# Opening of a fused convolution and two-MLP kernel: both tap sums on GpSimd at once, four low weight parts moved to GpSimd, one ScalarE rounding moved up

**Profiler page.** How to read it: one execution, slowest core, us unless ns; L and a number is a source line. 1 busy time by engine, 2 the same in 40 slices (tenths; PEclk the granted TensorE clock), 3 DMA queues, 4 the chain that set the end, 5 groups by cost and what they waited for, 6 DMA issues and landing times.

```text
span 1119.9 us, 22859 instructions
## 1 busy us (share of the span) xinstructions
PE 1114.1 (99%) x9718; PEld 916.0 (82%) x9718; DVE 855.1 (76%) x773; ACT 691.9 (62%) x691; POOL 12.7 (1%) x29
## 2 busy tenths in 40 slices
PE   9999999999999999999999999999999999999998
PEld 6888888888888888888888888888888888888887
DVE  8999878776787778867778777787767877766655
ACT  7878755576655665566654666556656566665554
POOL 4000000000000000000000000000000000000000
PEclk9999999999999999999999999999999999999999
DMA  5022100100000000010000100001000000000000
GB/s 168 22 67 67 30 1 1 30 30 1 1 1 30 29 1 1 1 34 25 1 1 2 57 1 1 1 27 32 1 1 1 1 29 1 1 1 1 29 1 29
DMA packets 13044, 21.30 MB, mean 19 GB/s; under 512 B 1184, under 2 KB 5792, under 8 KB 12960
## 3 DMA queue, kind: packets, MB, share of 16 engines
q1 hardware_dynamic: 12880, 19.99, 5.9%
q0 software_dynamic: 64, 0.00, 0.0%
q10 hardware_dynamic: 16, 0.00, 0.0%
HBM read 13.70 MB, written 6.29 MB: 18 GB/s over the span
## 4 chain that ended last, share of the span: by engine, by line
PE 99%; DVE 1%; ACT 0%; issue 0%; ACTq 0%
PE h L913 31%; PE acc L1006 31%; PE acc_rem L1017 20%; PE h L926 15%; DVE mixed L725 0%; DVE mixed_rem L735 0%; PE acc L1035 0%; PE acc_rem L1038 0%; ACT L538 0%; PE acc L960 0%; PE acc L1096 0%; PE acc_rem L1096 0%; DVE x_lo L836 0%; PE h L1143 0%; ACTq L536 0%
## 5 line engine op out<-in xcount | busy, mean ns | idle before, releaser
L633 DVE SCALAR_TENSOR_TENSOR g<-r,per_row,h 128x1024 f32<-128x1024 f32 x128 | 161.9, 1278 | 94.2 <-ACT r L416 94.2
L439 ACT ACTIVATE g_hi<-g,per_row 128x1024 fp32r<-128x1024 f32 x127 | 146.4, 1153 | 114.3 <-PE acc_rem L1017 105.0
L413 ACT ACTIVATE r<-h,per_row 128x1024 f32<-128x1024 f32 x126 | 136.1, 1113 | 113.5 <-PE h L926 113.1
L416 ACT ACTIVATE r<-h 128x1024 f32<-128x1024 f32 x128 | 127.4, 1025 | 127.0 <-PE h L926 123.5
L913 PE MATMUL h<-x_rem,up_rem_hi 64*128 64x512 f32 x1016 | 197.8, 386 | 0.0
L1006 PE MATMUL acc<-g_lo,dn_hi 64*128 64x512 f32 x1012 | 197.0, 386 | 0.0
L1006 PE MATMUL acc<-g_hi,dn_hi 64*128 64x512 f32 x1012 | 197.0, 386 | 0.0
L1006 PE MATMUL acc<-g_hi,dn_lo 64*128 64x512 f32 x1012 | 197.0, 386 | 0.0
L1017 PE MATMUL acc_rem<-g_hi,dn_rem 64*128 64x512 f32 x1012 | 197.0, 386 | 0.0
L1017 PE MATMUL acc_rem<-g_lo,dn_rem 64*128 64x512 f32 x1012 | 197.0, 386 | 0.0
L657 DVE SCALAR_TENSOR_TENSOR g_lo<-g,per_row,g_hi 128x1024 fp32r<-128x1024 f32 x127 | 162.7, 1281 | 35.0 <-ACT g_hi L439 34.9
(11 more groups left out here) (184 smaller groups left out, 1377.4 us busy)
## 6 DMA issues: line engine op xcount, KB each, us to landing
xraw<-in_x SPq DMA_DIRECT2D x7, 518.0 KB, 4.3
out<-res SPq DMA_DIRECT2D x7, 512.0 KB, 3.2
stage<-in_moe_w_out SPq DMA_DIRECT2D x6, 384.0 KB, 3.4
xraw_rem<-in_x SPq DMA_DIRECT2D x14, 129.5 KB, 4.0
out<-shared SPq DMA_DIRECT2D x7, 256.0 KB, 3.4
stage<-in_moe_w_in SPq DMA_DIRECT2D x6, 256.0 KB, 4.7
stage<-in_moe_w_in SPq DMA_DIRECT2D x2, 512.0 KB, 5.1
xraw<-in_x SPq DMA_DIRECT2D x2, 256.0 KB, 2.8
```

The source lines that it names most:

```text
L413: nc.scalar.activation(r[k][:], h[k][:], ACT.Relu, scale=0.5, bias=half[:, 0:1]).then_inc(r_ready if two else relu_done[k], 1)
L416: nc.scalar.activation(r[k][:], h[k][:], ACT.Relu).then_inc(r_ready, 1)
L439: nc.scalar.activation(dst[:], g[k][:], ACT.Identity, bias=shift[:, 0:1]).then_inc(hi_ready, 1)
L633: nc.vector.scalar_tensor_tensor(g[k][:], r[k][:], scale[:, 0:1], h[k][:], ALU.mult, ALU.mult).then_inc(h_used, 1)
```

**Old kernel.**

| | before |
|---|---|
| time, median of 3 runs | 1122.02 us (1121.99 to 1122.08) |
| profiled execution's own time | 1122.05 us |
| its span | 1119.9 us |
| TensorE busy | 1114.1 us (99%) |
| VectorE busy | 855.1 us (76%) |
| ScalarE busy | 691.9 us (62%) |
| GpSimd busy | 12.7 us (1%), 29 instructions |
| chain that ended last | TensorE 99%, VectorE 1%, ScalarE 0% |

**Computes.**

```python
# x: (2, 4096, 192), weight: (8 heads, 7 taps), w_in: (192, 2048), w_out: (2048, 192), twice
w = exp(weight - max(weight)); w = w / (sum(w) + 1e-9)          # per head
x = causal 7-tap convolution of x along the sequence, 24 channels per head
h = x @ w_in;  g = where(h >= 1, h, where(h <= -1, 0, (h + 1) ** 2 / 4));  x = g @ w_out
h = x @ w_in2; r = maximum(h, 0); g = s * r * r + b;                       out = g @ w_out2
```

**Change tried.** GpSimd waits for the taps of both parts and sums them in five operations on both, where it ran five for each part. It then makes the low parts of weight pieces 0 to 3, which VectorE made before, and no longer waits for them ahead of piece 4. VectorE takes one reciprocal in place of two and makes the low part of batch 0 ahead of the rem taps 5 and 6. ScalarE rounds batch 1 between the high parts of pieces 4 and 5, not after both.

```diff
-        three = sb("three", [P, 3])
+        three = sb("three", [P, 2, 3])
@@ gpsimd
-            for part, (ready, count) in enumerate(((taps_step, 3), (rem_taps_ready, 1))):
-                pool.wait_ge(ready, count)
-                row, total = taps[:, part, :], tsum[:, part:part + 1]
-                nc.gpsimd.tensor_tensor(three[:], row[:, 0:3], row[:, 3:6], ALU.add).then_inc(sum_step, 1)
...
-                nc.gpsimd.tensor_scalar(total, total, 1e-9, None, ALU.add).then_inc(sum_step, 1)
+            pool.wait_ge(taps_step, 3)
+            pool.wait_ge(rem_taps_ready, 1)
+            nc.gpsimd.tensor_tensor(three[:], taps[:, :, 0:3], taps[:, :, 3:6], ALU.add).then_inc(sum_step, 1)
...
+            nc.gpsimd.tensor_scalar(tsum[:], tsum[:], 1e-9, None, ALU.add).then_inc(sum_step, 1)
+            for n in range(4):
+                for cols, hi, lo in piece_parts(0, n):
+                    pool.wait_ge(w1_hi_done, parts(0, n + 1))
+                    nc.gpsimd.tensor_tensor(lo, cols, hi.bitcast(F32), ALU.subtract).then_inc(w1_lo_done, 1)
             for i, (cols, hi, lo) in enumerate(piece_parts(0, 4)):
-                if i == 0:
-                    pool.wait_ge(w1_lo_done, lo_count(3))
-                else:
+                if i == 1:
                     pool.wait_ge(g_ready, 1)
@@ scalar
             weights_hi(0, 4)
-            weights_hi(0, 5)
             act.wait_ge(mixed_pe_done, 1)
             nc.scalar.activation(X2[0][:, 1, :], mixed_pe, ACT.Copy,
                                  scale=taps[:, 0, TAPS:TAPS + 1]).then_inc(mixed_pe_hi, 1)
+            weights_hi(0, 5)
             act.wait_ge(first_rem_mix, TAPS - 1)
-            act.wait_ge(sums_ready, 2)
@@ vector
             dve.wait_ge(sum_step, 5)
-            nc.vector.reciprocal(taps[:, 0, TAPS:TAPS + 1], tsum[:, 0:1]).then_inc(sums_ready, 1)
-            weights_lo(0, 0)
+            nc.vector.reciprocal(taps[:, :, TAPS], tsum[:]).then_inc(sums_ready, 1)
             mix_first_rem(4)
-            weights_lo(0, 1)
-            mix_first_rem(5)
-            dve.wait_ge(sum_step, 10)
-            nc.vector.reciprocal(taps[:, 1, TAPS:TAPS + 1], tsum[:, 1:2]).then_inc(sums_ready, 1)
             dve.wait_ge(x_hi_done[0], 1)
             nc.vector.scalar_tensor_tensor(X2[1][:, 0, :], mixed[:, 0, :], taps[:, 0, TAPS:TAPS + 1],
                                            X2[0][:, 0, :].bitcast(F32), ALU.mult, ALU.subtract).then_inc(x_lo_done[0], 1)
+            mix_first_rem(5)
             mix_first_rem(6)
...
-            weights_lo(0, 2)
-            weights_lo(0, 3)
+            dve.wait_ge(w1_lo_done, lo_count(3))
```

More of the change, by code:

```diff
@@ L68, in build @@
         xraw_rem = sb("xraw_rem", [P, HALO + T])
-        spare = sb("spare", [P, 144])
+        spare = sb("spare", [P, 136])
         up_hi = [sb(f"up_hi{n}", [P, FF], F32R) for n in (1, 2)]
@@ L363, in _ @@
             pool.dma_start(shift[:], b.partition_broadcast(P)).then_inc(scalars_loaded, 16)
-            for part, (ready, count) in enumerate(((taps_step, 3), (rem_taps_ready, 1))):
-                pool.wait_ge(ready, count)
-                row, total = taps[:, part, :], tsum[:, part:part + 1]
-                nc.gpsimd.tensor_tensor(three[:], row[:, 0:3], row[:, 3:6], ALU.add).then_inc(sum_step, 1)
[L368 to L374, removed]
-                nc.gpsimd.tensor_scalar(total, total, 1e-9, None, ALU.add).then_inc(sum_step, 1)
+            pool.wait_ge(taps_step, 3)
+            pool.wait_ge(rem_taps_ready, 1)
+            nc.gpsimd.tensor_tensor(three[:], taps[:, :, 0:3], taps[:, :, 3:6], ALU.add).then_inc(sum_step, 1)
+            pool.wait_ge(sum_step, 1)
+            nc.gpsimd.tensor_tensor(tsum[:], three[:, :, 0], three[:, :, 1], ALU.add).then_inc(sum_step, 1)
+            pool.wait_ge(sum_step, 2)
+            nc.gpsimd.tensor_tensor(tsum[:], tsum[:], three[:, :, 2], ALU.add).then_inc(sum_step, 1)
+            pool.wait_ge(sum_step, 3)
+            nc.gpsimd.tensor_tensor(tsum[:], tsum[:], taps[:, :, TAPS - 1], ALU.add).then_inc(sum_step, 1)
+            pool.wait_ge(sum_step, 4)
+            nc.gpsimd.tensor_scalar(tsum[:], tsum[:], 1e-9, None, ALU.add).then_inc(sum_step, 1)
[3 more added lines that the diff above has]
+                    nc.gpsimd.tensor_tensor(lo, cols, hi.bitcast(F32), ALU.subtract).then_inc(w1_lo_done, 1)
             for i, (cols, hi, lo) in enumerate(piece_parts(0, 4)):
-                if i == 0:
-                    pool.wait_ge(w1_lo_done, lo_count(3))
-                else:
+                if i == 1:
                     pool.wait_ge(g_ready, 1)
```

**Estimate beforehand.** TensorE's stream, its start hanging on VectorE, was taken as the bound. Batch 1's low part 0.3 us earlier and TensorE's prompter pickup gave a 0.4 us gain: 1121.6 us against 1122.0, range 1121.1 to 1122.1.

**Outcome.** The kernel needs nearly the same time, 0.19% more.

| | before | after |
|---|---|---|
| time, median of 19 runs each | 1122.12 us (1121.96 to 1123.05) | 1124.28 us (1124.10 to 1124.82) |
| ratio to before | 1 | 1.0019, 95% interval 1.0012 to 1.0025 |
| span of the profiled execution | 1119.9 us | 1122.2 us (its own time 1124.25 us) |

The kernel became 2.2 us slower. The forecast was 0.4 us faster. The spans differ by 2.3 us, and in every stretch from 20 to 1000 us TensorE is busy all the time in both kernels, so the loss lies in the opening.

The account below looks back on a forecast made before the run.

Parts of the forecast that it names:

- only a shift of its start can reach the end: TensorE, busy 99% of the span: the change can only pull forward its stream's start, and that shift reaches the end nearly whole.
- land off the path: GpSimd's four low parts, 0.74 us each, end near 11.6 us; TensorE wants the first at 12.4, leaving slack.
- VectorE's mixing up to the reciprocal at 10.77 us is untouched: VectorE in the opening: the change leaves its mixing up to the reciprocal at 10.77 us as it was.
- The prediction's time for GpSimd's end, 11.6 us: GpSimd: sums end at about 8.3 us, then four low parts at 0.74 us end near 11.6 us.
- strongest way to the other side: GpSimd slows VectorE's five operations before the reciprocal by 0.13 us each: costs 0.6 us, ends at 1122.3; no separate chance.
- within 0.2% of the kernel before: Whole kernel's time against 1122.0 us: within 0.2% given 96%, faster by more 2%, slower 2%.
- The gain of 0.4 us: TensorE's start: it takes up batch 1's low part at about 14.7 to 14.8 us, not 15.19; gain 0.4 us.
- said: 13.9: VectorE: batch 1's low part starts near 13.9 us, 0.3 us earlier than before.
- said: 14.7 to 14.8: TensorE, its queue drained, takes up batch 1's low part at about 14.7 to 14.8 us, before at 15.19.

**Why the prediction was wrong.**

- **What sets the time.** It was said that TensorE is busy 99% of the span and that only a shift of its start can reach the end. Right: VectorE's low part of batch 1 came 2.26 us later, TensorE took it up 2.08 us later (15.19 to 17.27 us), and the end moved by 2.16 us (1122.12 to 1124.28).
- **The step that failed.** It was said that GpSimd's four low parts cost 0.74 us each and "land off the path", and that VectorE's mixing up to the reciprocal at 10.77 us is untouched. GpSimd indeed had slack; VectorE did not. The main cause of the loss is that a GpSimd pass that reads SBUF (the on-chip working memory) and a VectorE operation with two SBUF inputs hold each other up. VectorE's mixing operation with its two 128x512 inputs went from 0.66 us of the chain to 1.13 us beside each of three 128x256 subtractions, to 1.05 us beside the end of the fourth, and to 1.71 us beside the 128x512 subtraction of piece 4. That sums to 3 x 0.47 + 0.39 + 1.05 = 2.85 us. From it goes what the change took from VectorE there, two low parts and a reciprocal, which occupied 0.32, 0.34 and 0.07 us from start to start. 2.12 us remain, of the 2.26 seen. Another 0.12 us is the last rem tap, which now stands directly behind the one before it on the same tile and took 0.03 + 0.75 us in place of 0.66. The prediction's time for GpSimd's end, 11.6 us, was also off its own sum (8.3 + 4 x 0.74 is 11.3); the passes ended at 12.86 us, and nobody waited for them.
- **Shown by experiment.** With the five subtractions on GpSimd turned into memsets, which read nothing, and all else as in the change, the kernel took 1121.94 us, 2.3 us less, and the mixing operations were back at their old length. With the low parts back on VectorE it took 1122.21 us. Four useless GpSimd subtractions put into that kernel brought it to 1124.35 us, four multiplications with one input to 1123.10 us, four memsets to 1122.46 us (all three with one more memset ahead, which delays them alike).
- **The half that was not seen at all.** The change also lets GpSimd start piece 4 without waiting for VectorE's last low part. With GpSimd held at this place until VectorE's low part of the rem rows was done, the kernel took 1123.16 us, 1.1 us less. The prediction did not price this line.
- **The rival was named and under-priced.** The prediction's strongest way to the other side was that GpSimd slows VectorE's mixing, at 0.13 us for each of five operations, to end at 1122.3 us. No row stood behind the 0.13 us, and the stated range ended at 1122.1 us, below this rival. The price was 0.47 us for each of three, and 0.39 and 1.05 us behind them. That the time would stay within 0.2% of the kernel before, to which the prediction gave 96%, came true at 0.19%. That is luck: the size and the direction were both missed. 0.74 us for GpSimd's pass came from a moment when VectorE's operation took one of its inputs from TensorE's output memory; such a pair does not collide (VectorE's, of 128x1024, took its usual 1.23 us there). The row is true, but it shows a pair of another kind.
- **The gain of 0.4 us.** With the collision removed by memsets, batch 1's low part started at 13.99 us (said: 13.9), and five of eleven runs took 1121.34 to 1121.68 us, as forecast (1121.6). Five took 1121.94 to 1122.29 us and one 1123.31. The one traced, at 1122.20 us, shows what held it: TensorE took the low part up at 15.37 us (said: 14.7 to 14.8), because its own mixing of batch 1 ended only at 13.23 us. The passes of this mixing are 0.86 us apart at first and 0.43 later, and in the traces of these kernels the change comes at moments from 7.1 to 10.5 us. This limit was left out of the sum. That the moment also differs between runs of one kernel, and so makes the groups, is inferred from their distance and not traced. The order of VectorE's and ScalarE's work was no cause beyond the 0.12 us above: with GpSimd held at piece 4 and the old order the kernel took 1123.29 us, with the new order 1123.16 us.

**What to carry to other kernels.**

An idle GpSimd is not free while VectorE works on two operands in SBUF: count each GpSimd pass that reads SBUF as time on VectorE, and take the price of both from rows where these two kinds meet. Put such passes beside VectorE operations that read TensorE's output memory, or where VectorE waits. A wait that looks superfluous may be what keeps two engines apart; before it goes, ask what will run beside the freed work.

**What the runs showed of the hardware.**

- Beside VectorE operations with two SBUF inputs, a GpSimd subtraction of 128x256 held VectorE off by 0.47 us, one of 128x512 by 1.05 us; a one-input pass of 128x256 by 0.13 to 0.17 us; a memset of 128x256 or 128x512 not at all. GpSimd loses too: its 128x256 subtraction took 1.17 us in place of 0.74, the 128x512 one 1.45 in place of 1.30.
- The rows fit two engines that alternate operation by operation: each of three mixing operations in a row lost the same 0.47 us, to one GpSimd pass each, and the starts of both engines lay 1.13 to 1.15 us apart.
- VectorE operations with one input in TensorE's output memory lost nothing beside GpSimd's reads (1.22 to 1.23 us for 128x1024, with or without).
- TensorE's passes in the opening went from 0.86 to 0.43 us spacing at moments from 7.1 to 10.5 us in the traces of these kernels, while the granted clock read 1.00 throughout. Kernels whose start hangs on these passes show their times in groups 0.4 to 0.5 us apart.
